# Reordering the first head's opening: score passes ahead of cluster turns, a later rounding, and more multiplied zeros

## The diff under test

The first head's rounding on ScalarE and its remainder on VectorE go in two halves of 384 columns, each with its count. The copy that gives k_A of head 0 moves from GpSimd to VectorE. TensorE makes the first passes (part 0) of the first two score tiles ahead of the turns of head 0's clusters, and the turned k rows are copied by VectorE (512 columns) and ScalarE (256). Turned k columns 512 to 767 go to another PSUM bank. ScalarE's rounding of the third head (high_qk(1, 0)) comes behind the first two exponentials. choose_rank(1) on VectorE and take_clusters(0, 1) on ScalarE move ahead of probability work, turn_clusters(1, 1) ahead of the turns of tile 2, and split_v(0, 0) on GpSimd behind the third head's remainder. Of the matmuls of zeros, 48, 16 and 48 become 42, 12 and 20, and three further places get 17, 11 and 12, a fourth 14.

```diff
--- before.py
+++ after.py
@@ -216,6 +216,7 @@
         mix_loaded = sem("mix_loaded")
         qk_loaded = pair("qk_loaded")
         v_loaded = pair("v_loaded")
+        first_half_high = sem("first_half_high")
         qk_high = sem("qk_high")
         first_split_low = sem("first_split_low")
         qk_split = sem("qk_split")
@@ -322,9 +323,10 @@
 
             return 7 * BANK + i % 2 * P if i <= UP_AT else (i - 2) % 3 * 2 * BANK
 
-        def first_rows(i):
-
-            return psum[0:C, (4 + i) * BANK:(4 + i) * BANK + S // 2].bitcast(BF16)
+        def first_rows(i, t, n):
+
+            b, t = (6, t - 4) if i and t >= 4 else (4 + i, t)
+            return psum[0:C, b * BANK:(b + 1) * BANK].bitcast(BF16)[:, t * P:(t + n) * P]
 
         def pair_bank(par, m):
 
@@ -436,7 +438,7 @@
                 h = 2 * g + par
 
                 if first and par == 0:
-                    sp.wait_ge(first_split_low, 1)
+                    sp.wait_ge(first_split_low, 2)
                     dst, src = low_rows(0)[0]
                     sp.dma_start(dst.bitcast(F32), src.bitcast(F32)).then_inc(parts_moved[0], 16)
                     sp.wait_ge(k_lower_high, 1)
@@ -643,16 +645,13 @@
 
             pool.wait_ge(scale_set, 2)
             pool.wait_ge(const_mem, 10)
-            pool.wait_ge(k_again_loaded, 16)
-            pool.wait_ge(first_split_low, 1)
-            pool.tensor_copy(k_A[0][0:D, :], conv_all[0:D, :]).then_inc(k_again_high, 1)
             pool.wait_ge(k_lower_high, 1)
             pool.wait_ge(clusters, 3)
-            split_v(0, 0)
             pool.wait_ge(qk_split, 1)
             scale_qk(1, 0)
             choose(1)
             low_qk(1, 0)
+            split_v(0, 0)
             split_v(0, 1)
             scale_qk(1, 1)
             for first, end, b in ((1, H // 2 + 1, 0), (H // 2 + 1, NH // 2 - 1, 1)):
@@ -895,7 +894,10 @@
 
             nc.scalar.activation(neg_max[:, 3:4], descending[:, 0:1], ACT.Exp)
             act.wait_ge(scale_set, 2)
-            high_qk(0, 0)
+            act.wait_ge(qk_loaded[0], 32)
+            for half, done in zip((slice(0, HALF), slice(HALF, S)), (first_half_high, qk_high)):
+                nc.scalar.activation(qk_hi[0][:, half], qk_raw[0][:, half], ACT.Copy, scale=scale_rows[:, 0:1]
+                                     ).then_inc(done, 1)
             act.wait_ge(cent_turned, 1)
             act.wait_ge(cent_zeroed, 1)
             for i in range(2):
@@ -903,6 +905,7 @@
                 nc.scalar.copy(cent_blocks[rows, :, 2 * i * C:2 * (i + 1) * C].rearrange("p h (a c) -> p h a c", a=2),
                                bank(7, 2 * P)[rows].rearrange("p (a h c) -> p h a c", a=2, c=C)
                                ).then_inc(cent_ready, 1)
+            act.wait_ge(first_half_high, 1)
             act.wait_ge(qk_high, 1)
             nc.scalar.copy(q_A[0][0:D, :], qk_hi[0][0:D, :].bitcast(F32)).then_inc(first_q_rows, 1)
             nc.scalar.copy(q_B[0][0:D, :], qk_hi[0][0:D, :].bitcast(F32)).then_inc(first_q_rows, 1)
@@ -910,18 +913,19 @@
             high_qk(0, 1)
             act.wait_ge(const_mem, 10)
             nc.scalar.copy(U_turn[:, :, 0:P], identity[:].unsqueeze(1).broadcast_to([P, NT, P])).then_inc(U_laid, 1)
+            act.wait_ge(first_k_turned, 1)
+            nc.scalar.copy(k_B[0][D:D + C, 4 * P:S], first_rows(1, 4, 2)).then_inc(first_cluster_cols, 1)
             act.wait_ge(clusters_turned, 1)
-            first_two = slice(0, 2 * P)
-            nc.scalar.copy(q_B[0][D:D + C, first_two], first_rows(0)[:, first_two]).then_inc(first_cluster_cols, 1)
-            nc.scalar.copy(q_B[0][D:D + C, 2 * P:S], first_rows(0)[:, 2 * P:S]).then_inc(clusters_out, 1)
+            nc.scalar.copy(q_B[0][D:D + C, 0:2 * P], first_rows(0, 0, 2)).then_inc(first_cluster_cols, 1)
+            nc.scalar.copy(q_B[0][D:D + C, 2 * P:S], first_rows(0, 2, 4)).then_inc(clusters_out, 1)
+            exp_tile(0, 0, 0)
+            exp_tile(1, 1, 0)
             act.wait_ge(first_q_rows, 2)
             high_qk(1, 0)
-            exp_tile(0, 0, 0)
-            exp_tile(1, 1, 0)
             for n in range(3):
-                high_probs(n, n, n // 2)
                 if n == 2:
                     take_clusters(0, 1)
+                high_probs(n, n, n // 2)
                 exp_tile(n + 2, n + 2, 0)
             period(0, 0, True, first=True)
             period(0, 1, True)
@@ -1273,10 +1277,14 @@
                         sum_low(1)
 
 
-            dve.wait_ge(qk_high, 1)
             dve.wait_ge(scale_set, 2)
-            nc.vector.scalar_tensor_tensor(qk_lo[0][:], qk_raw[0][:], scale_rows[:, 0:1], qk_hi[0][:].bitcast(F32),
-                                           ALU.mult, ALU.subtract).then_inc(first_split_low, 1)
+            for half, done in zip((slice(0, HALF), slice(HALF, S)), (first_half_high, qk_high)):
+                dve.wait_ge(done, 1)
+                nc.vector.scalar_tensor_tensor(qk_lo[0][:, half], qk_raw[0][:, half], scale_rows[:, 0:1],
+                                               qk_hi[0][:, half].bitcast(F32),
+                                               ALU.mult, ALU.subtract).then_inc(first_split_low, 1)
+            dve.wait_ge(k_again_loaded, 16)
+            nc.vector.tensor_copy(k_A[0][0:D, :], conv_all[0:D, :]).then_inc(k_again_high, 1)
             dve.wait_ge(k_again_high, 1)
             nc.vector.tensor_tensor(k_B[0][0:D, :], conv_all[0:D, :], k_A[0][0:D, :].bitcast(F32),
                                     ALU.subtract).then_inc(first_k_rows, 1)
@@ -1297,7 +1305,7 @@
             nc.vector.tensor_scalar(cluster_rows[:, 1, :, :], of[:, 1, :, :], 0.0, None,
                                     ALU.is_equal).then_inc(clusters, 1)
             dve.wait_ge(first_k_turned, 1)
-            nc.vector.tensor_copy(k_B[0][D:D + C, :], first_rows(1)).then_inc(first_k_rows, 1)
+            nc.vector.tensor_copy(k_B[0][D:D + C, 0:4 * P], first_rows(1, 0, 4)).then_inc(first_k_rows, 1)
             dve.wait_ge(qk_high, 2)
             nc.vector.scalar_tensor_tensor(qk_lo[1][:], qk_raw[1][:], scale_rows[:, 0:1], qk_hi[1][:].bitcast(F32),
                                            ALU.mult, ALU.subtract).then_inc(qk_split, 1)
@@ -1308,10 +1316,10 @@
             mark_best(1)
             for n in range(3):
                 max_tile(n + 2, n + 2)
+                if n == 0:
+                    choose_rank(1)
                 low_probs(n, n, n // 2, 0)
                 low_probs(n, n, n // 2, 1)
-                if n == 0:
-                    choose_rank(1)
             period(0, 0, True)
             period(0, 1, True)
             with dve.Fori(1, NH // 2 - 1) as g:
@@ -1560,20 +1568,21 @@
 
         @block.tensor
         def _(pe):
-            def keep_warm(times):
+            def keep_warm(times, b=6):
 
                 for _ in range(times):
-                    nc.tensor.matmul(psum[:, 7 * BANK - P:7 * BANK], nothing[:], nothing[:], start=True, stop=True)
+                    nc.tensor.matmul(psum[:, (b + 1) * BANK - P:(b + 1) * BANK], nothing[:], nothing[:],
+                                     start=True, stop=True)
 
             pe.wait_ge(nothing_set, 1)
-            keep_warm(48)
+            keep_warm(42)
             pe.wait_ge(const_mem, 10)
 
             def compare(g, par, h8):
 
                 h = 2 * g + par
                 if isinstance(h, int) and h == 0:
-                    pe.wait_ge(first_split_low, 1)
+                    pe.wait_ge(first_split_low, 2)
                 else:
                     pe.wait_ge(qk_split, h)
                 if not (isinstance(h, int) and h < 2):
@@ -1882,34 +1891,38 @@
                 last = nc.tensor.transpose(psum[:, 7 * BANK + i * P:7 * BANK + (i + 1) * P],
                                            cent_parts[:, i, :, :].rearrange("p a d -> p (a d)"), identity[:])
             last.then_inc(cent_turned, 1)
-            keep_warm(16)
+            keep_warm(12)
             pe.wait_ge(cent_ready, 2)
             compare(0, 0, 0)
-            keep_warm(48)
-            pe.wait_ge(clusters, 3)
-            for i, turned in ((1, first_k_turned), (0, clusters_turned)):
-                for t in range(NT):
-                    last = nc.tensor.transpose(first_rows(i)[:, t * P:(t + 1) * P], cluster_rows[:, i, t, :],
-                                               identity_bf[:])
-                last.then_inc(turned, 1)
+            keep_warm(20)
             pe.wait_ge(parts_moved[0], FIRST_DMAS)
             pe.wait_ge(k_again_high, 1)
             pe.wait_ge(k_lower_high, 1)
             pe.wait_ge(first_q_rows, 1)
             for n in range(2):
                 score(n, n, parts=(0,))
+            keep_warm(17)
+            pe.wait_ge(clusters, 3)
+            for i, turned in ((1, first_k_turned), (0, clusters_turned)):
+                for t in range(NT):
+                    last = nc.tensor.transpose(first_rows(i, t, 1), cluster_rows[:, i, t, :], identity_bf[:])
```

(9 more changed lines are left out.)

## The computation

```python
q_assign = argmax(einsum('bhsd,hcd->bhsc', q_n, c_n))     # 2 batches, 8 heads, 768 rows, 64 wide, 16 clusters
k_assign = argmax(einsum('bhsd,hcd->bhsc', k_n, c_n))
scores = where(q_assign == k_assign, q @ k.T / sqrt(64), -1e9)
attn = softmax(scores)                                     # per head, 768 x 768
x = attn @ v                                               # heads joined: 2 x 768 x 512
u = x + (x.transpose @ U @ V).transpose                    # rank 32
x = u + relu(u @ w_ch1) @ w_ch2                            # 2048 wide
h = relu(x @ w_in)                                         # 1024 wide
out = (h * sigmoid(conv3(h))) @ w_out
```

## The kernel as it stood

| | |
|---|---|
| median of 3 runs | 656.96 us (656.8 to 657.47) |
| the profiled execution | 658.42 us, span 656.6 us |
| mean granted TensorE clock | 0.997 |
| PE busy | 650.6 us (99%) |
| DVE busy | 466.8 us (71%) |
| ACT busy | 418.7 us (64%) |
| POOL busy | 285.8 us (44%) |
| share of PE in the chain that ended last | 97% |

### Its profile

One profiled execution on the slowest core, in us unless ns is written; L12 is line 12 of the kernel. 1 busy time (PEld: TensorE's weight loads), 2 busy tenths in 40 slices (PEclk: granted clock), 3 DMA queues, 4 the chain that ended last, 5 costly groups with the idle time before them and its releaser, 6 DMA issues.

```text
span 656.6 us, 12957 instructions
## 1 busy us (share of the span) xinstructions
PE 650.6 (99%) x4221; PEld 610.9 (93%) x4221; DVE 466.8 (71%) x820; ACT 418.7 (64%) x885; POOL 285.8 (44%) x339
## 2 busy tenths in 40 slices
PE   8999999999999999999999999999999999999997
PEld 8899999999999999999999999999999999999996
DVE  6899999999999996964444666444443478867655
ACT  7788888888888887754444454355443347556554
POOL 3556666555566433265555555777754100000000
PEclk9899999999999999999999999999999999999999
DMA  5665545455653331012222222212221212222422
GB/s 131 163 178 134 135 126 125 122 139 151 143 148 102 91 103 49 17 49 66 74 76 78 77 64 66 65 65 65 64 65 49 81 38 63 64 64 64 130 65 96
DMA packets 36382, 59.85 MB, mean 91 GB/s; under 512 B 7984, under 2 KB 14608, under 8 KB 36336
## 3 DMA queue, kind: packets, MB, share of 16 engines
q1 hardware_dynamic: 36112, 59.03, 32.9%
q10 hardware_dynamic: 224, 0.23, 0.1%
HBM read 36.72 MB, written 4.62 MB: 63 GB/s over the span
## 4 chain that ended last, share of the span: by engine, by line
PE 97%; DVE 2%; issue 0%; ACT 0%; DVEq 0%
PE psum L1753 20%; PE psum L1723 17%; PE psum L1685 11%; PE psum L1645 10%; PE psum L1611 10%; PE psum L1779 10%; PE psum L1623 10%; PE psum L1586 3%; PE psum L1803 2%; PE psum L1656 2%; PE psum L1566 1%; PE psum L1827 0%; DVE neg_max L1192 0%; PE psum L1598 0%; DVE probs_T_lo L1203 0%
## 5 line engine op out<-in xcount | busy, mean ns | idle before, releaser
L1203 DVE TENSOR_TENSOR probs_T_lo<-psum,probs_T_hi 128x384 fp32r<-128x384 f32 x192 | 97.6, 550 | 4.1 <-ACT probs_T_hi L798 4.0
L1192 DVE TENSOR_REDUCE neg_max<-psum 128x1 f32<-128x768 f32 x96 | 91.4, 953 | 9.6 <-PE psum L1611 6.4
L788 ACT ACTIVATE probs<-psum,neg_max 128x768 f32<-128x768 f32 x96 | 87.6, 913 | 4.3 <-DVE neg_max L1192 3.6
L1623 PE MATMUL psum<-identity,probs 128*128 128x128 f32 x576 | 79.9, 275 | 0.9 <-DVE probs_T_lo L1203 0.9
L1645 PE MATMUL psum<-probs_T_hi,v_parts 128*128 128x256 f32 x288 | 79.3, 305 | 0.0
L710 POOL TENSOR_TENSOR k_B<-rawB,q_B 128x512 fp32r<-128x512 f32 x32 | 41.6, 1301 | 71.0 <-ACT q_B L868 71.0
L1645 PE MATMUL psum<-probs_T_lo,v_parts 128*128 128x256 f32 x288 | 72.3, 280 | 0.0
L1611 PE MATMUL psum<-k_A,q_A 128*128 128x512 f32 x192 | 70.5, 370 | 0.5 <-ACT probs L788 0.5
L1623 PEld LDWEIGHTS psum<-identity,probs 128*128 128x128 f32 x576 | 65.9, 141 | 2.1 <-issue 1.6
L1611 PE MATMUL psum<-k_B,q_B 80*128 80x512 f32 x192 | 61.2, 342 | 0.0
L798 ACT CAST probs_T_hi<-psum 128x384 fp32r<-128x384 f32 x96 | 46.1, 480 | 23.0 <-PE psum L1623 21.9
(11 more groups left out here) (240 smaller groups left out, 1868.9 us busy)
## 6 DMA issues: line engine op xcount, KB each, us to landing
rawB<-in_moe_w_ch SPq DMA_DIRECT2D x32, 256.0 KB, 2.6
k_A<-qk_hi SPq DMA_DIRECT2D x30, 192.0 KB, 4.2
rawA<-in_moe_w_ch SPq DMA_DIRECT2D x16, 256.0 KB, 3.3
qk_raw<-in_moe_w_ch SPq DMA_DIRECT2D x16, 256.0 KB, 3.0
rawA<-in_moe_w_in SPq DMA_DIRECT2D x16, 256.0 KB, 2.7
rawB<-in_moe_w_out SPq DMA_DIRECT2D x16, 256.0 KB, 3.0
qk_raw<-in_q SPq DMA_DIRECT2D x16, 192.0 KB, 3.3
v_raw<-in_v SPq DMA_DIRECT2D x16, 192.0 KB, 2.4
```

The costliest lines, as they stand in the source:

```text
L788: nc.scalar.activation(probs[s][:], psum[:, s * 2 * BANK:s * 2 * BANK + S], ACT.Exp, bias=neg_max[:, i % 4:i % 4 + 1], scale=1.0, accum_ou ...
L1192: nc.vector.tensor_reduce(neg_max[:, i % 4:i % 4 + 1], psum[:, s:s + S], AX.X, ALU.max, negate=True).then_inc(maxed, 1)
L1203: nc.vector.tensor_tensor(lo[:, t0:t1, cols], bank(b, (t1 - t0) * P).rearrange("p (t n) -> p t n", n=P), hi[:, t0:t1, cols].bitcast(F32), ...
L1623: last = nc.tensor.transpose(psum[:, at:at + P], probs[i % 2][:, t * P:(t + 1) * P], identity[:])
```

## Expected

The prediction took a serial chain over three engines to bound the first 25 us, with TensorE almost without gaps behind it. Its terms, 0.6 plus 1.2 minus 0.4, gave about 1.4 us sooner: 655.5 us, range 654.7 to 657.1.

## Measured

The kernel needs nearly the same time, 0.12% less.

The kernel after took 657.00 us (median of 22 executions, 656.65 to 657.50), the kernel before 658.15 us in the 22 executions beside them (656.80 to 659.04). The ratio is 0.9988, 95% interval 0.9983 to 0.9994: 0.12% faster, as are the means, 657.84 and 657.05 us, 0.79 us apart. The medians are 1.15 us apart, because the median of before lies in the upper of the two groups told of next. The profiled execution took 657.22 us with a span of 655.4 us, where the profiled one of before took 658.42 us with 656.6 us: 1.2 us less in both.

What follows compares the result with a forecast made beforehand.

Steps and rivals of the forecast that it cites:

- the clock's term: TensorE's clock, at half from 17 to 19 us, would hold with zeros after the comparison: 1.2 us sooner.
- The 0.6 us from the sooner start: Opening: halved rounding, fewer zeros, score passes moved ahead; first maximum at about 13.85 instead of 14.45 us.
- The 0.4 us said to be given back: Up to 26 us, third head's moved rounding, VectorE's order and 14 zeros before second tile's turns cost about 0.4 us.
- The other side: Shorter opening zeros or a gap move the clock's fall elsewhere: about 657.5 to 658.5 us; over 0.2% slower, chance 0.10.

## Review

### Why the prediction was wrong in its time, and where its mechanism held

**Main cause: TensorE's clock, in half of the executions.** In 56 executions of the kernel before whose clock was recorded, 28 have a mean granted clock of 0.996 or 0.997 and medians of 658.68 and 658.56 us on two chips; the other 28 have 0.999 or 1.0 and medians of 657.13 and 657.43. None of 33 executions of the kernel after fell below 0.999; they took 657.00 and 657.09 us. In the trace of before the clock was 0.50 from 17 to 19 us, the 1.2 GHz of its two levels; after, it was 1.00, 2.4 GHz. Twelve multiplications by zeros behind the second comparison, put alone into the kernel before, held the clock in 12 of 12 executions. With the same twelve taken out of the kernel after, 6 of 12 fell and took 658.62 to 659.17 us, the others 656.89 to 657.26. The 1.15 us between the medians is in part luck: 12 of the 22 executions of before lay in the slower group. In a second timing, where 9 of 21 did, the medians were 0.58 us apart. By the means, which don't jump so, the kernel after was 0.79 us faster in the first timing, 0.72 of it because before has a slower group, and 0.78 us in the second, 0.54 of it for that reason.

**The step that failed: the gain was read from one execution and taken off others.** The prediction found about 1.4 us to gain in the profiled execution, which had the fall, and took it off a median of 656.96 us whose three executions (656.80 to 657.47 us) all lie in the group without it. The profiled execution itself took 658.42 us; less 1.4 us that is 657.0, what was measured. The difference of 1.5 us between 658.42 and 656.96 stood beside the profile and went unused. The fall was taken to be a fixed feature of the kernel, and it comes in about every second execution, where it costs 1.1 to 1.6 us. For the three executions that the sum started from, the clock's term was nothing, and the other two terms, 0.6 less 0.4 us, would have given about 656.8 us.

**The size of the clock's cost was about right.** It was put at 1.2 us, from score matmuls of 1.60 against 0.77 us and turns of 1.29 against 0.91. The six turns of the fourth tile end 1.1 us earlier after, and the spans differ by 1.2 us. Between the medians of the two groups of before lie 1.6 us on one chip and 1.1 us on the other, and 1.6 us in the kernel after without its twelve zeros.

**The 0.6 us from the sooner start came in some executions, and not all of it reached the end.** The prediction had the first maximum start 0.6 us sooner, by the halved rounding, fewer opening zeros and the score passes moved ahead. VectorE's line of the first maxima starts at 14.36 us in the trace of before, so 0.6 us sooner is 13.76. After, it started at 14.13 us where the centroids landed 2.5 us after their issue, and at 13.76 in a second trace, where they landed after 1.8. The 48 opening zeros of before end near 6.2 us, about as late as the late centroids of the trace after were ready (6.20 us), so such a landing would cost before next to nothing, while the 42 leave TensorE idle until the centroids come (1.42 us in the trace after). Against undisturbed executions of before the kernel after gains nothing in the first timing (lower group 656.95, after 657.00 us) and 0.34 us in the second.

**The 0.4 us said to be given back measured about 0.2 us, and the later rounding has no part in it.** The prediction laid it to the third head's later rounding, to VectorE's order and to 14 zeros ahead of the second tile's turns. Putting the rounding back changed nothing: 657.11 against 657.09 us, and 4.31 against 4.29 us from first maximum to first remainder. The whole term can be read from two traces at full clock, that of the kernel before with the twelve zeros added and that of the kernel after. VectorE's and TensorE's timelines in the first of the two:

```profile
14.19 1.82 DVE L1192 TENSOR_REDUCE neg_max<-psum 128x1 f32<-128x768 f32 x2
```

```profile
22.76 0.92 PE L1624 MATMUL psum<-identity,probs 128*128 128x128 f32 x6
```

From the first maximum to the turns of the fourth tile it is 8.57 us there and 8.76 us after (14.13 to 22.89). The 14 zeros alone were not tried. An estimate from these single traces is then 0.23 less 0.19 us, next to nothing, for the first trace after, and 0.60 less 0.2, 0.4 us, for the second, against 0 and 0.34 us in the two timings.

**The reordering is worth more than that without its zeros, if the clock is set aside.** With all four groups of added zeros out, the kernel took 658.47 us and every execution fell, so that it was no faster than before. But four of its executions, with a mean clock of 0.997, took 657.58 to 657.88 us, and the fallen ones of before had a median of 658.68: 0.9 us less at like clock. In its trace the turns of the fourth tile ended 0.86 us ahead of before, in spite of a like fall. With only the twelve zeros out, the fallen executions took 658.69 us, the same as before. So what the reordering gains and what the 17, 11 and 14 zeros take back nearly cancel. Which group takes it was not tried, but two traces with a fall point at the 14: the second tile's turns, behind those zeros, started at 20.56 us with them and at 19.42 without, where the first maxima were only 0.28 us apart (13.92 and 13.64). Where the fall lay in the four executions at 0.997 was not seen, as none of them was profiled.

**What can end a sooner start is the transfer of the next head's cluster rows.** With the third head's rounding back in its old place the start ran 0.3 us ahead in the trace, yet the second head's first score matmul came at 26.69 us against 26.63, just behind rows that landed at 26.6. In the kernel before with twelve zeros it waited 0.35 us for them, at 27.46. The reordered choice and turn of the second head's clusters send these rows 0.9 us earlier (23.87 against 24.78 us), and there TensorE did not wait. The prediction did not look at this transfer. The traces have 1.9 to 3.4 us from the issue of these 48 KB to their landing. The load on the transfer engines does not sort them: 2.0 us with mean busy shares of 0.16 and 0.52 in the two windows behind the issue, 3.2 us with 0.38 and 0.08. The Trainium skill, on the page "DMA: Bandwidth & Descriptors", in the section "Anatomy of one DMA — SWDGE (gpsimd) path", gives a nearly fixed 2.0 us for a transfer issued by GpSimd, most of it until the last byte is confirmed, and the bytes at 436 GB/s besides; an estimate from these figures for 48 KB is 2.1 us. These transfers are issued by SyncE, and the traces agree only for the fastest of them.

**The other side did not come.** No execution of the kernel after shows a fall elsewhere. How it could have looked is seen with all four groups of zeros out. All 12 executions fall. In one of them a 0.99 us wait for the rows of a later head at 56 us was followed by a second stretch at 0.50, and that one took 660.5 us. What made those rows late was a store of clusters to DRAM that took 3.5 us instead of 1.7.

### What to carry to other kernels

Before a saving is taken off a median, set the profiled execution's own time beside it: where they are 1.5 us apart, the trace may show a loss that the median doesn't have, and what is saved of that loss counts only for the share of executions that suffer it. Look at the single times for groups, and at the mean clock of each execution; a few zeros in the one gap ahead of the fall can be worth more than a reordering, if they end before the wait that they fill. Compare kernels at like clock too, or a real saving stays hidden behind a fall, as the 0.9 us of the reordering alone did here. A sooner start is worth only as much as the slack of the next transfer on its way.

### What the runs showed of the hardware

A gap of 0.46 us, behind small comparison matmuls, comes before the half clock in the traces of before, of the kernel after without the twelve zeros and of the one without all four groups. The first two kernels lost the clock in 28 of 56 and in 6 of 12 executions, the third in 12 of 12. No execution of the first two with the clock held was profiled, so that its gap was as long is taken and not shown. The opening shows the same scatter: 42 multiplications by zeros took 3.79, 3.84 and 4.66 us in different executions.

```profile
0.99 4.66 PE L1574 MATMUL psum<-nothing 128*128 128x128 bf16 x42 [0.99 <-DVE nothing L1133]
```

That line is of the second profile of the kernel after; in its first it was 3.79 us. The Trainium skill, on the page "TensorE: Matmul & The Clock Gate", in the section "What's actually happening", says that the monitor behind the gate is "free-running", that it doesn't start anew with the kernel, and that the moment at which the clock rises therefore varies from run to run. The durations of the 42 zeros agree with that. Whether the same makes the clock fall in one execution and not in the next was not shown by a run.

The granted clock stands at 1.00 in the windows of the opening, although 42 matmuls in 4.66 us are 0.11 us each and the 20 zeros after the comparison, in 1.29 us, 0.06 each. In the first 5 us the durations tell more than that column.

The clusters of each head go to DRAM and come back as rows, two transfers one after the other. The store of 96 KB took 1.6 or 1.7 us from issue to landing in most cases, and 2.2 and 3.5 us in two that made the rows late, the load of 48 KB behind it 1.9 to 3.4 us.
